# An attention, routing and gated-MLP kernel: the MLP takes its rows in expert order, and the output rows are scattered by token number

**Profile.** One profiled execution on the slowest core, in us unless ns is written; L12 is line 12 of the kernel. 1 busy time (PEld: TensorE's weight loads), 2 busy tenths in 40 slices (PEclk: granted clock), 3 DMA queues, 4 the chain that ended last, 5 costly groups with the idle time before them and its releaser, 6 DMA issues.

```text
span 650.7 us, 9896 instructions
## 1 busy us (share of the span) xinstructions
PE 598.5 (92%) x3104; PEld 499.0 (77%) x3105; DVE 298.1 (46%) x679; ACT 258.8 (40%) x559; POOL 48.7 (7%) x105
## 2 busy tenths in 40 slices
PE   4899999981889999999948999999999999999997
PEld 3397699971668888888837888888888888888886
DVE  7265366656642642462214544444534443444442
ACT  5376377751522622442103334343433343433332
POOL 5110200000111111111110000000000000000000
PEclk9999999995789999999987999999999999999999
DMA  7764022212771451101117333333533333533301
GB/s 197 186 146 136 11 66 64 64 50 82 241 272 35 161 184 41 48 32 43 49 52 245 102 97 94 97 97 98 161 97 98 97 98 97 162 97 97 98 16 64
DMA packets 90697, 67.87 MB, mean 104 GB/s; under 512 B 32112, under 2 KB 75120, under 8 KB 90672
## 3 DMA queue, kind: packets, MB, share of 16 engines
q1 hardware_dynamic: 86704, 57.32, 29.9%
q0 software_dynamic: 2240, 7.08, 3.2%
q10 hardware_dynamic: 1728, 3.15, 1.3%
HBM read 58.10 MB, written 9.70 MB: 104 GB/s over the span
## 4 chain that ended last, share of the span: by engine, by line
PE 85%; DMA 4%; ACT 4%; DVE 4%; issue 2%; SPq 0%; DVEq 0%; POOLq 0%
PE bank L1078 10%; PE bank L1079 10%; PE bank L1080 10%; PE bank L1091 5%; PE bank L1090 5%; PE bank L1089 5%; PE bank L848 4%; PE bank L1028 4%; PE bank L1030 4%; PE bank L1029 4%; PE bank L1009 3%; PE bank L1008 3%; PE bank L1007 3%; PE bank L856 2%; PE bank L1016 2%; ACT probs L585 2%
## 5 line engine op out<-in xcount | busy, mean ns | idle before, releaser
L1394 DVE TENSOR_TENSOR hid<-bank,sig 128x512 f32<-128x512 f32 x36 | 24.9, 692 | 138.2 <-PE bank L1080 138.2
L1078 PE MATMUL bank<-x_hi,w_hi_g 128*128 128x512 f32 x144 | 57.3, 398 | 0.9 <-DVE x_lo L1387 0.9
L1079 PE MATMUL bank<-x_lo,w_hi_g 128*128 128x512 f32 x144 | 56.8, 395 | 0.0
L1080 PE MATMUL bank<-x_hi,w_lo_g 128*128 128x512 f32 x144 | 56.7, 393 | 0.0
L1078 PE MATMUL bank<-x_hi,w_hi_v 128*128 128x512 f32 x144 | 56.1, 390 | 0.0
L1079 PE MATMUL bank<-x_lo,w_hi_v 128*128 128x512 f32 x144 | 56.1, 390 | 0.0
L1091 PE MATMUL bank<-w_hi_o,hid_lo 128*128 128x512 f32 x144 | 56.1, 390 | 0.0
L1090 PE MATMUL bank<-w_lo_o,hid_hi 128*128 128x512 f32 x144 | 56.1, 390 | 0.0
L1089 PE MATMUL bank<-w_hi_o,hid_hi 128*128 128x512 f32 x144 | 56.1, 390 | 0.0
L1080 PE MATMUL bank<-x_hi,w_lo_v 128*128 128x512 f32 x144 | 56.1, 389 | 0.0
L585 ACT ACTIVATE probs<-probs,neg_max 128x184 f32<-128x184 f32 x96 | 42.2, 440 | 28.4 <-DVE neg_max L1183 28.2
(11 more groups left out here) (192 smaller groups left out, 1183.1 us busy)
## 6 DMA issues: line engine op xcount, KB each, us to landing
stage_g<-in_moe_w_gate_dram SPq DMA_DIRECT2D x36, 256.0 KB, 3.3
stage_v<-in_moe_w_val_dram SPq DMA_DIRECT2D x36, 256.0 KB, 3.7
stage_o<-in_moe_w_out_dram SPq DMA_DIRECT2D x36, 256.0 KB, 2.6
w_raw<-in_moe_w_dram SPq DMA_DIRECT2D x6, 1024.0 KB, 5.0
w_raw<-in_moe_w_dram SPq DMA_DIRECT2D x3, 2048.0 KB, 9.1
q_in<-in_q_dram SPq DMA_DIRECT2D x12, 256.0 KB, 3.2
k_raw<-in_k_dram SPq DMA_DIRECT2D x6, 512.0 KB, 5.5
x_tokens<-x_tile SPq DMA_DIRECT2D x12, 256.0 KB, 2.1
```

Source lines behind the costliest of these rows:

```text
L1078: pe.matmul(bank[w][:, :], w_hi[u][w][:, cols], x2_hi[:, tg, kk, :], start=(kk == 0), stop=False)
L1079: pe.matmul(bank[w][:, :], w_hi[u][w][:, cols], x2_lo[:, tg, kk, :], start=False, stop=False)
L1080: last = pe.matmul(bank[w][:, :], w_lo[u][w][:, cols], x2_hi[:, tg, kk, :], start=False, stop=(kk == KD - 1))
```

**Timings so far.**

| what | value |
| --- | --- |
| median of 3 runs | 654.77 us |
| profiled execution, its time | 652.51 us |
| profiled execution, its span | 650.7 us |
| PE busy in the span | 598.5 us (92%) |
| DVE / ACT / POOL busy | 298.1 / 258.8 / 48.7 us |
| granted TensorE clock, mean | 0.969 |
| chain that ended last | PE 85%, DMA 4%, ACT 4%, DVE 4%, issue 2% |
| 8 transposes of `h_sb` on PE (L1016) | 1.03 us |
| one indirect scatter of y on POOL (L506) | 1.00 us busy, 2.7 us to landing |
| one load of 1 MB of y (L421), median to landing | 9.0 us |
| stage_g / stage_v loads of the MLP, around its start | 4.2 / 5.6 us to landing |

**Reference program.**

```python
def _moe_ref(x, w_gate, w_output_gate, w1, w2):          # x 1536x512, w1 8x512x1024, w2 8x1024x512
    logits = x @ w_gate
    e_idx = np.argmax(logits, axis=1)
    ...
    gate_w = probs[np.arange(N), e_idx]
    eom = 1.0 / (1.0 + np.exp(-(x @ w_output_gate)))
    for e in range(E):
        mask = e_idx == e
        h = np.maximum(x[mask] @ w1[e], 0.0)
        ye = h @ w2[e]
        out[mask] = gate_w[mask, None] * eom[mask, e, None] * ye

def _moe2_ref(x, w_gate, w_val, w_out):                  # 512x1536, 512x1536, 1536x512
    gate = 1.0 / (1.0 + np.exp(-(x @ w_gate)))
    val = x @ w_val
    return gate * val @ w_out
```

**Modification.** The rows of `x_tokens` get 8 more columns, in which the factor of each token is stored, so that a gather brings it along; the factor is computed ahead of the ranks. The copy of y out of PSUM multiplies by it. A block's y is stored as 128 consecutive rows at a row number from a table, in expert order without gaps: the next block of another expert overwrites the padding. The MLP reads `y_tokens` in that order, and SyncE loads group `tg` as soon as enough blocks are stored (`T_DONE`: blocks - 8, blocks - 4, blocks). The first four tiles are turned ahead of the last block's `down`, into banks 6, 7, 0 and 1. Once the MLP has begun, a second one-hot product (`order`) finds the token number of each row, and GpSimd scatters the output tiles by it.

```diff
-    x_dram = nc.dram_tensor("x_tokens", [N_TOK, DM], F32, kind="Internal").ap()
-    y_dram = nc.dram_tensor("y_tokens", [N_TOK, DM], F32, kind="Internal").ap()
+    x_dram = nc.dram_tensor("x_tokens", [N_TOK, XW], F32, kind="Internal").ap()      # XW = DM + 8
+    y_dram = nc.dram_tensor("y_tokens", [N_TOK + P, DM], F32, kind="Internal").ap()
...
-            return bank[2 + kk if tg == 0 else 6 + kk % 2]
+            return bank[(6, 7, 0, 1)[kk] if tg == 0 else 6 + kk % 2]
...   SyncE
+            sp.wait_ge(factor_ready, 1)
+            sp.dma_start(x_dram[:, DM:XW].rearrange("(n p) w -> p n w", p=P), factor[:, :, :]).then_inc(f_stored, 16)
...
-            sp.wait_ge(y_scattered, 16 * blocks)
...
-            for t in range(4):
-                sp.dma_start(y_in[:, t, :], y_dram[t * P:(t + 1) * P, :]).then_inc(y_loaded[t], 16)
-            for tg in range(1, TG):
-                sp.dma_start(y_in[:, 4 * tg:4 * tg + 4, :],
-                             y_dram[tg * 512:(tg + 1) * 512, :].rearrange("(t p) n -> p t n", p=P)).then_inc(y_loaded[3 + tg], 16)
+            sp.wait_ge(w1_split, KD * n_exp)
+            sp.wait_ge(w2_split, KF // 2 * n_exp)
+            sp.wait_ge(rows_ready, 1)
+            for tg in range(TG):
+                done = sp.value_load(table[0:1, T_DONE + tg:T_DONE + tg + 1], min_val=NT - 4 * (TG - 1 - tg), max_val=NBLK)
+                sp.wait_ge(y_stored, 16 * done)
+                load_y(tg)
...   GpSimd
-                pool.indirect_dma_start(out=y_dram, out_offset=bass.IndirectOffsetOnAxis(ap=scatter_cur[:, 0:1], axis=0),
-                                        in_=y_cur[:, :], in_offset=None, bounds_check=N_TOK - 1, oob_is_err=False)\
-                    .then_inc(y_scattered, 16)
+                row = pool.value_load(table[0:1, bass.ds(T_ROW + i, 1)], min_val=0, max_val=N_TOK)
+                pool.dma_start(y_dram[bass.ds(row, P), :], y_cur[:, :]).then_inc(y_stored, 16)
...
+            pool.wait_ge(f_stored, 16)
             gather(0)
...
+            pool.wait_ge(out_idx_ready, 1)
+            for tg in range(TG):
+                for i in range(4):
+                    pool.wait_ge(o_copied[i], tg + 1)
+                    pool.indirect_dma_start(out=out, out_offset=bass.IndirectOffsetOnAxis(ap=out_idx[:, 4 * tg + i:4 * tg + i + 1], axis=0),
+                                            in_=o_sb[i][:, :], in_offset=None).then_inc(out_stored[i], 16)
...   ScalarE: the two Exp of the factor now stand ahead of split_gv(0), split_gv(1) and split_o(0)
-                for i in range(4):
-                    row = (tg * 4 + i) * P
-                    act.wait_ge(o_copied[i], tg + 1)
-                    act.dma_start(out[row:row + P, :], o_sb[i][:, :]).then_inc(out_stored[i], 16)
...   TensorE
-            down(blocks - 1, pe.value_load(table[0:1, bass.ds(T_KTH + blocks - 1, 1)], min_val=0, max_val=E - 1))
...
-                pe.wait_ge(y_scaled, 4 * tg + 4)
+                pe.wait_ge(y_loaded[tg], 16)
...
+            def order():
+                pe.wait_ge(place_ready, 3)
+                for t in range(NT):
+                    last = pe.matmul(bank[6][:, 0:2 * NT], lane_hot[:, t, :],
+                                     block_val[:, t, :, 0:NT].rearrange("p a b -> p a b"), start=(t == 0), stop=(t == NT - 1))
+                last.then_inc(order_done, 1)
...
             prepare_first()
+            down(blocks - 1, pe.value_load(table[0:1, bass.ds(T_KTH + blocks - 1, 1)], min_val=0, max_val=E - 1))
...
+                if tg == 0:
+                    order()
                 with pe.Fori(1, 3) as j:
                     two_steps(j)
...   VectorE: the factor's chain (dif ... reciprocal) now stands right behind onehot, and ends in
+            dve.reciprocal(factor[:, :, :], bc(fsum[:, 3, :], XW - DM)).then_inc(factor_ready, 1)
...
+            step(dve.scalar_tensor_tensor(out=pad[:, :], in0=nblk[:, :], scalar=float(P), in1=bank[1][:, 0:E],
+                                          op0=ALU.mult, op1=ALU.subtract))
...   (six more short steps, to the table of rows and to place, the row of every token)
+            dve.tensor_copy(table[:, T_ROW:T_DONE + TG], table_f[:, T_ROW:T_DONE + TG]).then_inc(rows_ready, 1)
...
+                dve.tensor_copy(fac[:, bass.ds(i, 1)], xg[:, DM:DM + 1])
+                dve.tensor_copy(x_cur[:, :], xg[:, 0:DM]).then_inc(xcur_ready, 1)
...
-                dve.tensor_copy(y_cur[:, :], bank[5][:, :])
-                dve.tensor_copy(scatter_cur[:, :], scatter_idx[:, bass.ds(i, 1)]).then_inc(y_ready, 1)
+                dve.tensor_scalar(y_cur[:, :], bank[5][:, :], fac[:, bass.ds(i, 1)], None, ALU.mult).then_inc(y_ready, 1)
...
-                    dve.tensor_scalar(y_in[:, t, :], y_in[:, t, :], factor[:, t:t + 1], None, ALU.mult).then_inc(y_scaled, 1)
+            def find_places():
+                step(dve.tensor_copy(slot_i[:, 0, :], place[:, :]))
...
+                dve.tensor_tensor(lane_hot[:, :, :], bc(slot_f[:, 1, :], P), bc_mid(iota_p[:, :], NT), ALU.is_equal)\
+                    .then_inc(place_ready, 1)
...
             prepare(0, range(KD))
+            y_copy(blocks - 1)
             for tg in range(TG):
                 n0 = tg * NF
                 mlp_step(n0, 0)
                 split_o(1, n0 + 1)
...
+                if tg == 0:
+                    find_places()
                 mlp_step(n0 + 1, 1)
                 split_o(0, n0 + 2)
+                if tg == 0:
+                    find_tokens()
```

More of the change, by code:

```diff
@@ L51, in attention_moe_gated_mlp @@
     SCALE = float(D) ** -0.5
-    T_KTH, T_EXP, T_K, T_NB, T_SIZE = 0, NSLOT, NSLOT + E, NSLOT + E + 1, 64
+    T_KTH, T_EXP, T_K, T_NB, T_ROW = 0, NSLOT, NSLOT + E, NSLOT + E + 1, NSLOT + E + 2
+    T_DONE, T_SIZE = T_ROW + NSLOT, 64
+    XW = DM + 8
     assert (B, H, S, D) == (2, 8, 768, 64) and DM == 512 and F == 1024 and F2 % (2 * P) == 0 and E == 8
-    x_dram = nc.dram_tensor("x_tokens", [N_TOK, DM], F32, kind="Internal").ap()
-    y_dram = nc.dram_tensor("y_tokens", [N_TOK, DM], F32, kind="Internal").ap()
+    x_dram = nc.dram_tensor("x_tokens", [N_TOK, XW], F32, kind="Internal").ap()
+    y_dram = nc.dram_tensor("y_tokens", [N_TOK + P, DM], F32, kind="Internal").ap()
     ctx = ExitStack()
@@ L82, in attention_moe_gated_mlp @@
         logits = sb("logits", [P, NT, 2 * E])
-        factor = sb("factor", [P, NT])
+        factor = sb("factor", [P, NT, XW - DM])
         gather_idx = sb("gather_idx", [P, NSLOT], U32)
-        scatter_idx = sb("scatter_idx", [P, NSLOT], U32)
+        out_idx = sb("out_idx", [P, NT], U32)
         gather_cur = sb("gather_cur", [P, 1], U32)
-        scatter_cur = sb("scatter_cur", [P, 1], U32)
         table = sb("table", [1, T_SIZE], I32)
@@ L117, in attention_moe_gated_mlp @@
         block_val = sb("block_val", [P, NT, 2, NSLOT], BF16)
-        tok = sb("tok", [P, 4, NSLOT], F32)
+        tok = sb("tok", [P, 3, NSLOT], F32)
         le_blk = sb("le_blk", [1, NSLOT, E], F32)
+        le_used = sb("le_used", [1, NSLOT, E], F32)
+        le_pad = sb("le_pad", [1, NSLOT, E], F32)
+        row_f = sb("row_f", [1, NSLOT], F32)
+        pad = sb("pad", [P, E], F32)
+        cum_pad = sb("cum_pad", [P, E], F32)
+        shift = sb("shift", [P, E], F32)
+        moved = sb("moved", [P, NT], F32)
+        place = sb("place", [P, NT], F32)
         le_k = sb("le_k", [1, E, E], F32)
@@ L162, in attention_moe_gated_mlp @@
         w2_lo = sb("w2_lo", [P, 2, KF, DM], F32R, moe)
-        xg = sb("xg", [P, DM], F32, moe)
         x_cur = sb("x_cur", [P, DM], F32, moe)
@@ L170, in attention_moe_gated_mlp @@
         y_cur = sb("y_cur", [P, DM], F32, moe)
+        xg = sb("xg", [P, XW], F32, moe)
+        fac = sb("fac", [P, NSLOT], F32, moe)
         moe.close()
@@ L223, in attention_moe_gated_mlp @@
         table_ready = sem("table_ready")
-        index_ready = sem("index_ready")
+        rows_ready = sem("rows_ready")
+        factor_ready = sem("factor_ready")
+        f_stored = sem("f_stored")
+        place_ready = sem("place_ready")
+        order_done = sem("order_done")
+        out_idx_ready = sem("out_idx_ready")
         dif_ready = sem("dif_ready")
@@ L248, in attention_moe_gated_mlp @@
         y_ready = sem("y_ready")
-        y_scattered = sem("y_scattered")
+        y_stored = sem("y_stored")
         y_free = sem("y_free")
-        y_loaded = [sem(f"y_loaded{i}") for i in range(3 + TG)]
+        y_loaded = [sem(f"y_loaded{i}") for i in range(TG)]
         gv_loaded = [sem(f"gv_loaded{i}") for i in range(2)]
@@ L257, in attention_moe_gated_mlp @@
         o_lo = sem("o_lo")
-        y_scaled = sem("y_scaled")
         x2_turned = sem("x2_turned")
@@ L380, in _ @@
                 sp.wait_ge(x_ready, n + 1)
-                sp.dma_start(x_dram[n * P:(n + 1) * P, :], x_tile[n % 2][:, :]).then_inc(x_stored[n % 2], 16)
+                sp.dma_start(x_dram[n * P:(n + 1) * P, 0:DM], x_tile[n % 2][:, :]).then_inc(x_stored[n % 2], 16)
```

(115 more changed lines are left out.)

1 line of the change is left out of this document (removed).

**Estimate beforehand.** TensorE was taken to bound the kernel. Terms: -12.4 (seam) - 1.8 (clock) + 3 (weights) + 2.1 (one-hot) + 0.4 (routing) + 1.5 (tail) = -7.2 us, so 647.6 us; range 643.0 to 651.0.

**Outcome.** Run time went down by 0.72%.

| | before | after |
| --- | --- | --- |
| median | 654.77 us (5 runs, 654.33 to 656.81) | 650.37 us (5 runs, 649.78 to 651.78) |
| ratio | 1 | 0.9928, 95% interval 0.9907 to 0.9949 |
| profiled execution, time and span | 652.51, 650.7 us | 650.37, 648.7 us |
| PE busy | 598.5 us | 598.6 us |
| POOL busy | 48.7 us | 56.7 us |

The kernel is 4.4 us faster by the medians.

What follows compares the result with a forecast made beforehand.

Steps and rivals of the forecast that it cites:

- the clock: At the MLP's start: restart at clock 0.50 for 2.6 us and 0.83 for 3.0 us loses 1.8 us, to be gained.
- the second one-hot: In the MLP: TensorE waits about 1.5 us for VectorE's one-hot and takes 0.6 us for its product, 2.1 us lost.
- the tail: At the end: four output tiles go through GpSimd one after another at 1.0 us each, about 1.5 us later.
- the stall for the weights: Early in the MLP: step 2 weights land late behind 1 MB of y, delaying hid_lo; TensorE stalls about 3 us.
- the seam: Between the blocks' last product and the MLP's first: the MLP follows the last down at about 335.0, 12.4 us gained.
- high end of its range: 651.0 us: both stalls, for the weights and the one-hot, larger and the clock dropping in them.
- The routing: Ahead of the ranks: the factor's chain adds 0.4 us.
- The rival by which the factor's store holds up the first gather by 8 us or more: Factor's store, 1,536 pieces of 32 bytes, lands late; with late weights about 657 us; chance of slower overall 0.03.

**Why the prediction was right, and which of its terms were off.**

The forecast was 647.6 us, range 643.0 to 651.0, faster. Measured were 650.37 us: faster, inside the range, 2.8 us above the likeliest value. The gain was forecast as 7.2 us and was 4.4. The mechanism was the forecast one. Of its terms the clock, the second one-hot and the tail were each off by 1.8 us or more, and the stall for the weights by 1.0. The profiled pair is 2.0 us apart where the sum says 7.2: the seam between the blocks of the experts and the MLP gave 0.65 us more than forecast, the MLP took 1.86 us more, the tail 1.85 and the routing 0.23, and 1.91 us lie in the attention and the blocks, for which the sum held nothing.

**The main cause of the outcome.** Two things stand against each other. The MLP begins 13.05 us earlier after the last block's transposes, since its first group of rows no longer waits for the last block. Inside the MLP 6.4 us are lost again because the weights of its third step (step 2) come too late: ScalarE, whose program splits them ahead of a copy for the first step, sits 8.35 us until they land, TensorE idles 3.96 us behind it and then takes 2.5 us more for twelve products at half clock. As the 1.8 us that the clock cost at the old start of the MLP are gone, the MLP is 5.16 us longer on balance. In SyncE's program the loads of these weights stand behind a wait for the last block's store and behind a load of 1 MB of y. With these loads put ahead of the wait the kernel took 644.41 us, ratio 0.9838, and TensorE ran through that stretch without idle time. So the late weights cost 6.0 us of 650.37 (5.9 by the ratios 0.9928 and 0.9838). The prediction had the late weights as an idle time of 3 us; that they are the cause is shown by this run.

**The seam.** Predicted: the MLP at once behind the last down, 12.4 us gained. Measured: 13.05 us less from the last block's transposes of `h_sb` to the MLP's first product, which follows the down without a gap. The transposes of the first four tiles cost nothing there: the last down begins 2.70 us after the transposes of `h_sb`, 2.69 before. Some 9.1 us come from the early loads of y, with the factor already in the rows: with the tiles turned only behind the last down, the stretch took 12.2 us (21.3 before, 8.3 in the changed kernel). The other 3.9 us, the transposes moved ahead of the down, bought nothing: without them the kernel took 650.67 us, as the changed one. In its profiled execution (648.21 us) step 2 began 0.65 us earlier than in the changed kernel, counted from the transposes of `h_sb`, since the weights set when it could go on.

**The clock at the MLP's start.** Predicted: 1.8 us gained, since the clock no longer falls in the seam. This held for the seam, where it is 1.00, and failed as a term of the sum. The new idle time of 3.96 us brought the clock down to 0.50 once more, and twelve products took 5.18 us instead of 2.72, 2.5 us that no term of the prediction held; it named a falling clock only for the high end of its range. With 17 further matmuls in the idle time, whose results nobody reads, the same products ran at 0.40 us instead of 0.63; that kernel took 649.68 us, no measurable difference, since TensorE then waited for the second one-hot. The Trainium skill, "TensorE: Matmul & The Clock Gate", section "What's actually happening", says that "the default state is throttled, and activity releases the throttle"; that experiment's trace agrees, by these two numbers.

**The stall for the weights.** Predicted were 3 us of idle time on TensorE ahead of the first output products, measured 3.96. Counted from the MLP's first product, SyncE was expected to issue the loads of step 2 after 5 us and did after 5.6, ScalarE to use them after 11 us and did after 11.9, and `hid_lo`, the low half of step 0's rows that TensorE waits for, was expected after 14 us and came after 14.9. The wait for the store and the 1 MB of y ahead of them both hold them. With the weights issued behind the same wait, but ahead of the 1 MB of y, ScalarE began on them 3.9 us after their issue instead of 6.3, and the kernel took 646.29 us. The Trainium skill, "DMA: Bandwidth & Descriptors", section "Queues, rings and completion order", says that on each DMA engine the descriptors of a queue are consumed in ring order; this pair of runs, 4.1 us apart (650.37 and 646.29) for the order of the loads, agrees with it.

**The second one-hot.** Predicted: 1.5 us of waiting for the one-hot that VectorE builds to find each row's token, and 0.6 us for its product. Measured: no waiting and 0.32 us, because the output products at half clock lasted until 357.05, beyond the last one-hot row at 355.8. The wait was hidden, not absent: in the profiles of three kernels these products ran at full clock behind a wait for `hid_lo`, and there it came out as 0.96 to 1.00 us (the tiles turned late, the idle time filled with matmuls, and the weights ahead of the 1 MB of y but behind the store's wait). With the weights ahead of the wait there was none.

**The MLP together.** The prediction's terms for it come to +3.3 us; measured were +5.16, made of 3.96 of idle time, 2.5 of half clock and 0.3 of the product, less 1.8 of the old restart (4.9, and 0.2 unexplained).

**The tail.** Predicted 1.5 us for the indirect output stores, measured 3.35. GpSimd starts one every 1.27 us, not every 1.0 (0.97 busy and 0.30 between them), so the last starts at 644.11 though its tile is copied by 642.15, and the span ends 4.6 us after that start. Before, the last direct store started at 647.5 and the span ended 3.2 us later. So the prediction's term was too small in two places: the busy time of one store was taken as the spacing, which is 0.8 us, and the time from the last start to the end was left as it was, which is 1.4. With direct stores in plain row order in the same kernel, whose rows then stand in expert order, it took 647.26 us, 3.1 us less, and the tail was 3.86 us. The Trainium skill, "DMA: Bandwidth & Descriptors", section "Anatomy of one DMA — SWDGE (gpsimd) path", puts most of a transfer's fixed time behind its last byte, in the write's receipt. The trace does not bear this out for the last indirect store: its data moved from 645.67 to 646.29, so 1.56 us passed between its start (644.11) and its first data, and about 0.5 us between its last data and its landing, 2.7 us after the start. What fills the 1.9 us from there to the end of the span is not shown.

**The routing.** Predicted +0.4 us for the factor ahead of the ranks, measured +0.63. The rival by which the factor's store holds up the first gather by 8 us or more did not happen: the store was issued at 149.84 and landed 2.5 us later, the gather started at 159.95, 1.19 us after its index was set, as 1.16 us before the change. (Its time of about 657 us is also more than its own numbers give: 647.6 + 8 = 655.6.)

**What is not put down to the change.** The stage of the blocks was 0.66 us longer in the profile, 0.49 of it between the first product of the blocks and the first block's copy of y. Up to there TensorE has two stretches at half clock, and both lasted longer in the profile of after: 5.7 us against 5.3 behind the routing's idle time, and 3.2 against 2.7 some 20 us later, which at half rate costs 0.4 us. In the kernels of the experiments, which are the same up to there, the first lasted 3.2 to 5.3 us and the second 1.9 to 4.4, so this is not put down to the change. The first attention tile came 1.1 us later than before (40.51 against 39.43); in the five other kernels with the same attention it came at 39.54 to 41.10. What spreads it stays open, and so does whether the change has a part in it.

**What to carry to other kernels.**

When a stage is made to start earlier, go through everything that it consumes in its first steps, and ask of each load where it stands in its issuing queue: a load that needs nothing may stand behind a wait and behind bulk data that is needed much later. Issue what is needed first ahead of both.

If an engine's stream holds preparation for a later step ahead of work of this step, a late load stops this step too. And an idle time on TensorE can cost more than itself: here 3.96 us of it were followed by 2.5 us more at half clock.

**What the runs showed of the hardware that was not expected.**

- Indirect stores of 128 rows of 2 KB follow each other on GpSimd every 1.27 us, 0.97 of it busy. A direct store of the same 256 KB through GpSimd, that of y, is busy 0.57 us and lands in 2.3 us (median); the indirect scatter of y before the change landed in 2.7.
- TensorE's clock fell to 0.50 after an idle time of 3.96 us at the MLP's start, and after one of 3.77 us in the kernel with direct output stores, where the twelve products took 5.29 us. It stayed at 1.00 in the profiled execution in which the idle time before the MLP was 1.99 us, and after one of 0.84 us.
- After the routing, the clock comes back at a different moment in each execution. In the profiles of the changed kernel and of the five experiments, which do the same work up to there, it was at full rate 3.2 to 5.7 us after the first product of the blocks, and a second stretch at half clock, some 20 us after that product, lasted 1.9 to 4.4 us. The first block's copy of y came 26.3 to 27.9 us after the first product: 1.6 us of time without any difference in the work up to there.
